# A gate by tanh, mixing products moved between evictions, and constant products on TensorE

**Trace summary.** One profiled execution on the slowest core, in us unless ns is written; L12 is line 12 of the kernel. 1 busy time (PEld: TensorE's weight loads), 2 busy tenths in 40 slices (PEclk: granted clock), 3 DMA queues, 4 the chain that ended last, 5 costly groups with the idle time before them and its releaser, 6 DMA issues.

```text
span 1295.7 us, 22155 instructions
## 1 busy us (share of the span) xinstructions
PE 1115.6 (86%) x8162; PEld 839.6 (65%) x8163; DVE 822.6 (63%) x1639; ACT 591.4 (46%) x1031; POOL 432.0 (33%) x486
## 2 busy tenths in 40 slices
PE   5768789898699978879889989788589999999996
PEld 3557688787578867768778878787444444444443
DVE  6999979999999999979989978212501000000000
ACT  3566656675666666666666655422011111111110
POOL 1234435444445544345444533422021111111111
PEclk7578779989889999879899969989689999999998
DMA  6700010100100111000000000001914441441010
GB/s 147 216 19 20 19 26 16 42 20 19 32 19 20 31 25 26 1 14 2 13 1 14 2 13 2 7 7 64 351 55 158 156 157 35 164 165 32 32 40 4
DMA packets 81737, 70.84 MB, mean 55 GB/s; under 512 B 61991, under 2 KB 61991, under 8 KB 81642
## 3 DMA queue, kind: packets, MB, share of 16 engines
q1 hardware_dynamic: 77586, 58.26, 14.5%
q0 software_dynamic: 4000, 11.28, 2.7%
q10 hardware_dynamic: 56, 0.02, 0.0%
HBM read 60.08 MB, written 11.27 MB: 55 GB/s over the span
## 4 chain that ended last, share of the span: by engine, by line
PE 64%; ACT 13%; DVE 10%; issue 5%; POOL 5%; SPq 1%; DMA 1%; ACTq 0%; POOLq 0%; DVEq 0%
PE SIX L1195 12%; PE PM L1089 11%; PE PM L1211 10%; PE PM L1086 8%; PE SIX L1041 7%; PE SIX L1027 4%; DVE TOP L820 4%; DVE BIG L830 4%; PE SIX L1012 4%; POOL BIG L511 3%; ACT BIG L632 3%; ACT BIG L644 2%; PE SIX L1211 2%; ACT MT L665 2%; ACT BIG L638 2%
## 5 line engine op out<-in xcount | busy, mean ns | idle before, releaser
L820 DVE MAX8 TOP<-BIG 128x8 f32<-128x576 f32 x576 | 406.2, 742 | 46.9 <-ACT BIG L638 46.8
L830 DVE MATCH_REPLACE8 BIG<-TOP,BIG 128x576 f32<-128x576 f32 x432 | 316.0, 736 | 0.0
L511 POOL TENSOR_TENSOR BIG<-BIG 128x576 f32<-128x576 f32 x144 | 200.0, 1410 | 99.2 <-ACT BIG L627 97.7
L1089 PE MATMUL PM<-XM,WMIX 128*128 128x192 f32 (+3 forms) x1440 | 228.1, 314 | 5.2 <-ACT XROW L705 3.0
L1089 PEld LDWEIGHTS PM<-XM,WMIX 128*128 128x128 f32 x1440 | 208.1, 201 | 11.0 <-ACT XROW L705 3.2
L960 DVE TENSOR_SCALAR WMIX<-SIX 128x512 f32<-128x512 f32 x22 | 15.2, 691 | 271.4 <-PE SIX L1195 271.4
L1195 PE MATMUL SIX<-BIG,WMIX 128*128 x352 | 161.5, 602 | 5.2 <-ACT WMIX L757 4.4
L1086 PE MATMUL PM<-KSQ,WMIX 128*128 128x192 f32 (+3 forms) x960 | 155.6, 320 | 9.3 <-ACT LG L709 5.7
L1027 PE MATMUL SIX<-C,BIG 128*128 128x128 f32 x576 | 97.9, 306 | 68.7 <-ACT BIG L632 67.3
L1086 PEld LDWEIGHTS PM<-KSQ,WMIX 128*128 128x128 f32 x960 | 142.4, 206 | 13.5 <-ACT LG L709 5.7
L1041 PE MATMUL SIX<-BIG 128*64 128x65 f32 x2880 | 116.7, 245 | 25.7 <-ACT BIG L644 25.7
(11 more groups left out here) (127 smaller groups left out, 1025.7 us busy)
## 6 DMA issues: line engine op xcount, KB each, us to landing
BIG<-in_moe_w SPq DMA_DIRECT2D x16, 2048.0 KB, 13.3
x_rows<-XROW SPq DMA_DIRECT2D x24, 192.0 KB, 2.1
BIG<-in_k SPq DMA_DIRECT2D x32, 128.0 KB, 2.5
BIG<-in_q SPq DMA_DIRECT2D x32, 128.0 KB, 2.6
BIG<-in_v SPq DMA_DIRECT2D x32, 128.0 KB, 2.4
WMIX<-in_moe_w_k SPq DMA_DIRECT2D x1, 2048.0 KB, 9.3
WMIX<-in_moe_w_v SPq DMA_DIRECT2D x1, 2048.0 KB, 17.0
WMIX<-in_moe_w_r SPq DMA_DIRECT2D x1, 1024.0 KB, 11.4
```

Of the source, the lines that this page charges most:

```text
L511: nc.gpsimd.tensor_tensor(P[:, t, :], SC[n % 3][:, t, :], P[:, t, :], ALU.subtract).then_inc(sub_done, 1)
L820: nc.vector.max(TOP[:, n % 2, t, 8 * r:8 * r + 8], src[:, t, :]).then_inc(top, 1)
L830: nc.vector.match_replace(WK[:, t, :], TOP[:, n % 2, t, 8 * r:8 * r + 8], src[:, t, :], NEG).then_inc(top, 1)
L1089: last = nc.tensor.matmul(o, (wk if kind == "k" else wr)[:, c, f * 128:(f + 1) * 128], XM[:, at % 2, "kr".index(kind), c, 0:n], start=(c = ...
```

**Timings so far.**

| what | before |
|---|---|
| median of 3 runs | 1297.38 us (1286.59 to 1297.42) |
| profiled execution, its own time | 1297.47 us |
| its span | 1295.7 us |
| TensorE busy | 1115.6 us (86%) |
| VectorE busy | 822.6 us (63%) |
| ScalarE busy | 591.4 us (46%) |
| GpSimd busy | 432.0 us (33%) |
| attention steps | from the start to about 820 us |
| from 900 us to the end | router's end and experts, TensorE busy 357 of 396 us |

**Reference program.**

```python
# batch 4, 8 heads, 576 tokens, head size 64; model 512, hidden 1024
scores = q @ k.T / sqrt(64)
kth = np.partition(scores, -32, axis=-1)[..., -32:-31]
scores = np.where(scores >= kth, scores, -1e9)
attn = exp(scores - max(scores)); attn = attn / (sum(attn) + 1e-9)
x = attn @ v                                   # heads side by side: (4, 576, 512)

x_prev = x shifted by one token, zero first
xk = mu_k * x + (1 - mu_k) * x_prev
xr = mu_r * x + (1 - mu_r) * x_prev
k = maximum(xk @ w_k, 0)
r = 1 / (1 + exp(-(xr @ w_r)))                 # the gate
x = r * (k * k @ w_v)

logits = x @ w_gate; local = sigmoid(x @ w_local)
# each token goes to its best expert, or stays with its predecessor's
out = p[e] * (maximum(x @ w1[e], 0) @ w2[e])
```

**Change tried.** The gate is 0.5 * tanh(x / 2) + 0.5, tanh on ScalarE and the rest in one operation on GpSimd; VectorE has no part in it. Batches 1 and 2 are cut into four blocks, as batch 0 is. Mixing units run ahead of the copy of the turned tiles (place A, two at most) and ahead of the copy of the outputs (place B, one at most), where they ran at the end of a step, three or, in the last batch, four at most. GpSimd's operations follow the new order, and its `denominators` comes after the mixing. Chunk transposes (X) may run one step earlier. A new function `idle` puts products of constants, whose result nothing reads, into a place whose jobs fill less than 2.2 us (A) or 0.9 us (B, C) by the schedule's costs.

```diff
--- before.py
+++ after.py
@@ -51,10 +51,8 @@
 
 BLOCKS = []
 for _b in range(B):
-    if _b == 0:
+    if _b < B - 1:
         _cuts = [(0, 128, 0), (128, 256, 1), (256, 384, 2), (384, 576, 4)]
-    elif _b < B - 1:
-        _cuts = [(0, 192, 1), (192, 384, 2), (384, 576, 4)]
     else:
         _cuts = [(513, 576, 4), (0, 128, 0), (128, 256, 1), (256, 384, 2), (384, 513, 3)]
     BLOCKS += [(_b, _t0, _t1 - _t0, _b * CPB + _c) for _t0, _t1, _c in _cuts]
@@ -82,6 +80,12 @@
     return [f for f in range(CH) if last[f] == i]
 
 
+def overwritten(q):
+
+    c = q % CPB
+    return [i for i, (b, t0, n, _) in enumerate(BLOCKS) if b == q // CPB - 1 and t0 < min((c + 1) * 128, S) + 1 and t0 + n >= c * 128]
+
+
 
 
 
@@ -95,9 +99,10 @@
 
 
 ROOM = {"A": 2.9, "B": 1.4, "C": 1.5}
+BUSY = {"A": 2.2, "B": 0.9, "C": 0.9}
 ENDS = {"A": 2, "B": 1, "C": 2}
+UNITS = [(w, c) for w in range(2) for c in range(DC)]
 KQ_FIRST = [(kind, g, 0) for g in range(2) for kind in "KQT"]
-UNITS = [(w, c) for w in range(2) for c in range(DC)]
 
 
 def schedule():
@@ -110,7 +115,7 @@
         ready = g - 2 if g < PAIRS else (g // PAIRS - 1) * SPB + 3 * (g % PAIRS) + 4
         todo += [(kind, g, 0, ready) for kind in "KQT"]
     for q in range(B * CPB):
-        todo.append(("X", q, 0, chunk_end(q) + 3))
+        todo.append(("X", q, 0, chunk_end(q) + 2))
     for i, (b, t0, n, q) in enumerate(BLOCKS):
         for kind, total in (("k", FC), ("r", DC), ("v", DC)):
             todo += [(kind, i, x, 0) for x in range(packed(i, total)[1])]
@@ -122,11 +127,13 @@
     rank = {"K": 0, "Q": 0, "T": 0, "X": 1, "l": 2, "g": 2, "v": 2, "r": 2, "k": 2}
     todo.sort(key=lambda j: (rank[j[0]],))
 
-    def available(job, k):
+    def available(job, k, place):
 
         kind, at, x, ready = job
-        if k < ready:
+        if k < ready or kind == "X" and k == ready and place != "C":
             return False
+        if kind == "X":
+            return all(mixed.get((i, w, c), k) < k for i in overwritten(at) for w, c in UNITS)
         if kind in "kr":
             w = 0 if kind == "k" else 1
             before = at == 0 or all(("v", at - 1, y) in finished for y in range(packed(at - 1, DC)[1]))
@@ -146,7 +153,7 @@
             ends = ENDS[place] if k <= NSTEPS else 99
             while ends > 0 and (room > 0 or k > NSTEPS) and (started or todo):
                 if started is None:
-                    job = next((j for j in todo if available(j, k)), None)
+                    job = next((j for j in todo if available(j, k, place)), None)
                     if job is None:
                         break
                     todo.remove(job)
@@ -170,18 +177,18 @@
                         squared[job[1], job[2]] = at
                     if job[0] == "v":
                         scaled[job[1], job[2]] = at
-        free = 3 if k < NSTEPS - SPB else 4 if k <= NSTEPS else 2 * DC
-        for i, (b, t0, n, q) in enumerate(BLOCKS):
-            for w, c in UNITS:
-                if free and (i, w, c) not in mixed and drained.get(("X", q, 0), k + 1) <= k and all(
-                        finished.get((kind, i - 2, x), (k + 1, ""))[0] <= k
-                        for kind, total in ((("k", FC),) if w == 0 else (("r", DC),))
-                        for x in range(packed(i - 2, total)[1] if i > 1 else 0)):
-                    mixed[i, w, c] = k
-                    units.setdefault(k, []).append((i, w, c))
-                    free -= 1
-            if any((i, w, c) not in mixed for w, c in UNITS):
-                break
+        for place, free in (("A", 2), ("B", 1)) if k <= NSTEPS else (("A", 2 * DC), ("B", 0)):
+            for i, (b, t0, n, q) in enumerate(BLOCKS):
+                for w, c in UNITS:
+                    if free and (i, w, c) not in mixed and drained.get(("X", q, 0), k + 1) <= k and all(
+                            finished.get((kind, i - 2, x), (k + 1, ""))[0] <= k
+                            for kind, total in ((("k", FC),) if w == 0 else (("r", DC),))
+                            for x in range(packed(i - 2, total)[1] if i > 1 else 0)):
+                        mixed[i, w, c] = k
+                        units.setdefault((k, place), []).append((i, w, c))
+                        free -= 1
+                if any((i, w, c) not in mixed for w, c in UNITS):
+                    break
         k += 1
         assert k < 2 * NSTEPS
     return order, fill, evict, units, max(k, NSTEPS + 2) + 1
@@ -192,7 +199,7 @@
 NJOBS = len(JOBS)
 OUT_AT = {j: k for (k, _), js in EVICT.items() for j in js}
 OUT_AT.update((j, 0) for j in range(len(KQ_FIRST)))
-MIX_ORDER = [u for k in sorted(MIX_AT) for u in MIX_AT[k]]
+MIX_ORDER = [u for at in sorted(MIX_AT) for u in MIX_AT[at]]
 MIX_PLACE = {u: n for n, u in enumerate(MIX_ORDER)}
 
 
@@ -376,7 +383,7 @@
         tr_done, pt_ready = sem("tr_done"), sem("pt_ready")
         pv_done, o_ready, den_done, rc_done, norm_done = sem("pv_done"), sem("o_ready"), sem("den_done"), sem("rc_done"), sem("norm_done")
         job_done, job_out = sem("job_done"), sem("job_out")
-        mt_done, mix_done, ksq_done, one_done, sig_done, x1_done = sem("mt_done"), sem("mix_done"), sem("ksq_done"), sem("one_done"), sem("sig_done"), sem("x1_done")
+        mt_done, mix_done, ksq_done, sig_done, x1_done = sem("mt_done"), sem("mix_done"), sem("ksq_done"), sem("sig_done"), sem("x1_done")
         w_in = [sem(f"w_in{i}") for i in range(WSLOTS)]
         w_ready, init_out = sem("w_ready"), sem("init_out")
         route, route_pe, ex_done, seq_in = sem("route"), sem("route_pe"), sem("ex_done"), sem("seq_in")
@@ -546,13 +553,12 @@
                 wait(pool, job_out, j + 1)
                 nc.gpsimd.tensor_tensor(ks, ks, ks, ALU.mult).then_inc(ksq_done, 1)
 
-            def add_one(j):
+            def halve(j):
 
                 _, i, _ = JOBS[j]
-                n = BLOCKS[i][2]
-                fs = slices_of(JOBS[j])
+                sg = SG[:, slices_of(JOBS[j])[0]:slices_of(JOBS[j])[-1] + 1, 0:BLOCKS[i][2]]
                 wait(pool, job_out, j + 1)
-                nc.gpsimd.tensor_scalar(SG[:, fs[0]:fs[-1] + 1, 0:n], SG[:, fs[0]:fs[-1] + 1, 0:n], 1.0, None, ALU.add).then_inc(one_done, 1)
+                nc.gpsimd.tensor_scalar(sg, sg, 0.5, 0.5, ALU.mult, ALU.add).then_inc(sig_done, 1)
 
             def gate(j):
 
@@ -561,26 +567,33 @@
                 ds = slices_of(JOBS[j])
                 x1 = X1T[:, ds[0]:ds[-1] + 1, t0:t0 + n]
                 wait(pool, job_out, j + 1)
-                wait(pool, sig_done, i + 1)
+                wait(pool, sig_done, count_to("r", last_job("r", i)))
                 nc.gpsimd.tensor_tensor(x1, x1, SG[:, ds[0]:ds[-1] + 1, 0:n], ALU.mult).then_inc(x1_done, 1)
+
+            def products(k, place):
+                for j in EVICT.get((k, place), []):
+                    if JOBS[j][0] == "k":
+                        squares(j)
+                    if JOBS[j][0] == "r":
+                        halve(j)
+                    if JOBS[j][0] == "v":
+                        gate(j)
 
             for k in range(NSLOTS):
                 if 0 < k <= NSTEPS:
                     subtract(k - 1)
-                for place in PLACES:
-                    for j in EVICT.get((k, place), []):
-                        if JOBS[j][0] == "k":
-                            squares(j)
-                        if JOBS[j][0] == "r":
-                            add_one(j)
-                        if JOBS[j][0] == "v":
-                            gate(j)
+                products(k, "C")
+                products(k, "A2")
                 if k - 2 in SEEN:
                     normalize(k - 2)
+                products(k, "A3")
+                for u in MIX_AT.get((k, "A"), []):
+                    add_mix(*u)
+                products(k, "B")
+                for u in MIX_AT.get((k, "B"), []):
+                    add_mix(*u)
                 if k - 1 in SEEN:
                     denominators(k - 1)
-                for i, w, c in MIX_AT.get(k, []):
-                    add_mix(i, w, c)
 
 
             pool.wait_ge(route, ROUTE["list"])
@@ -677,10 +690,8 @@
                                          ACT.Copy).then_inc(job_out, 1)
                 elif kind == "X":
                     c = at % CPB
-
-                    for i, (_, t0, n, _) in enumerate(BLOCKS):
-                        if BLOCKS[i][0] == at // CPB - 1 and t0 < min((c + 1) * 128, S) + 1 and t0 + n >= c * 128:
-                            wait(act, mix_done, max(MIX_PLACE[i, w, d] for w, d in UNITS) + 1)
+                    for i in overwritten(at):
+                        wait(act, mix_done, max(MIX_PLACE[i, w, d] for w, d in UNITS) + 1)
                     if c < FULL:
                         nc.scalar.activation(XT[:, :, 1 + c * 128:1 + (c + 1) * 128], bank[:, :].rearrange("p (d x) -> p d x", d=DC),
                                              ACT.Copy).then_inc(job_out, 1)
@@ -696,7 +707,7 @@
                     elif kind == "r":
```

(32 more changed lines are left out.)

**Forecast.** It took VectorE's top-32 search to set the pace of the 72 attention steps. It wrote 1297 - 44 - 12 - 3 + 4 = 1238 us, likely between 1220 and 1260, with a chance of 0.91 for faster by over 1%.

**Effect.** The edit saved 4.5% of the run time.

The changed kernel takes 1232.55 us (median of 4 runs, 1231.2 to 1244.54), the kernel before 1296.81 us (4 runs, 1286.59 to 1297.42). The ratio is 0.9548, with a 95% interval of 0.9486 to 0.961: faster. (Two of the seven runs of the second set count as slow; without them its median is 1281.2 us.) So the gain is 64 us in its own set, and 49 to 55 us against those sets.

What follows compares the result with a forecast made beforehand.

Steps and rivals of the forecast that it cites:

- The reciprocals: VectorE's search stage in the attention steps: tanh removes ten sigmoid reciprocals, and all 44 us come off the time.
- ScalarE's tanh costs what its exponential did: Gate on ScalarE: tanh should cost the same as the exponential it replaces, so no time is added.
- The clock and the places of the mixing: Attention steps: constant products raise TensorE's early clock, mixing products fill ScalarE's waits; 12 us gained for both together.
- Behind the attention: After the attention steps: removing the two reciprocals there is worth about 3 us.
- 4 us lost: Debit: 16 more mixing units, and places where constant products run into a ready chain, cost 4 us.
- The way to a slower kernel: TensorE's queue: constant products hold back turns and scores, a step takes 0.9 us more, about 1360 us; slower: chance 0.04.
- The sum: Whole kernel: the terms written as 1297 - 44 - 12 - 3 + 4 = 1238 us.

Runs made afterwards that it cites:

- the second set: The last three follow-up experiments, run on another chip with the unchanged kernel before beside them, which took 1286.2 us there (median).
- those sets: The two sets of follow-up experiments, on two chips, in which the unchanged kernel before had medians of 1287.9 and 1286.2 us.

**Why the time came out as it did.**

**The main cause.** The kernel fell by 49 to 64 us because the chain through TensorE and ScalarE was shortened in several places, not because VectorE was relieved. The largest part is the products of constants, which raise TensorE's granted clock: by medians they gave 17 us alone (1270.56 against 1287.9 us; 11 us against those runs of the kernel before that had the higher clocks), and leaving them out of the changed kernel cost 23 us (1255.4 against 1232.55 us). Putting the mixing products back to the end of ScalarE's step, with GpSimd's additions and with the same schedule, cost 13 us (1245.41 us). The new cuts of two batches gave 12 us (1250.88 against 1263.23 us). Tanh gave 7 us alone (1281.11 against 1287.9 us) and 6 us in the changed kernel (1238.22 us without it), neither clear of what the clock does from run to run. Alone or added in turn, 17, 7, 12 and 13 make 49 of some 55 us. The rest is earlier chunk transposes, the split of the units over two places, and the remainder of GpSimd's new order, which no run took apart.

**The reciprocals: the step that failed.** The forecast read that VectorE sets the pace of the attention steps (busy 196.64 of 200 us) and said "I take all 44 us off the time" for the reciprocals that tanh takes away. The direction was right, the size six times too large. With tanh alone, VectorE's wait for scores ahead of the search grew from 46.9 to 74.4 us, and another small operation took 7.5 us more. Of the 7 us itself most is the clock: six runs of the kernel before at mean clocks of 0.914 to 0.920 took 1281.5 us by their median, and tanh alone, at 0.912 to 0.921, took 1281.1 us. Putting 56 us of reciprocals back into the changed kernel cost 6 us by the medians. The profiles of the two kernels alone would hide this. Up to the last search operation (MAX8) they differ by 45.7 us, VectorE waits 54.7 us in one and 53.7 in the other, and the reciprocals there are 46.0 us. But in the changed kernel the time that the reciprocals freed turned into waits, and the other parts of the change shortened the steps. A busy share of 98% did not mean that the next engine had room. TensorE was busy for 171.59 us of the same 200 us. In the chain of work that ended last, five lines of TensorE held 37% against VectorE's 27%, and 57% once VectorE was relieved. The Trainium skill, Perfetto Trace Analysis, section "Identifying the Most-Contended Engine", takes the engine with the highest occupancy as the one to optimise first. By that rule VectorE comes first here; this case's runs say that its relief is worth little, because a second chain was nearly as long.

**ScalarE's tanh costs what its exponential did: right.** An eviction of 128x512 took 589 ns with the exponential and 589 ns with tanh alone. The profile has one table load of 1.3 us, at the start, before and after. The Trainium skill, ScalarE: Activation LUTs, section "Table sets: the hidden batching unit", lists exp and tanh in one set, and the trace agrees: no switch is seen.

**The clock and the places of the mixing: right in mechanism, far too small.** The forecast gave the two together 12 us, from VectorE's idle time in an early stretch (12.2 us). They measured 17 to 23 us for the constant products and 13 us for the places. For the places it had ScalarE wait less and reach the scores sooner. It does, but TensorE has not made them yet: ScalarE's wait ahead of their copy grew from 51.6 to 87.7 us. The early clock did rise from 0.74 to 0.97. What the sum left out is that a quicker TensorE also shortens the waits of the later steps. With the constant products alone the 2880 matmuls with V took 226 ns each in place of 245, and VectorE's wait ahead of the search fell over all steps from 46.9 to 30.4 us. I had priced only the first 200 us, and by the idle time of one engine, not by the length of a step. The Trainium skill, TensorE: Matmul & The Clock Gate, section "What's actually happening", says that the gate is set by how busy the array has been recently. The windows agree: with products added in the gaps, TensorE busy 154.27 instead of 132.62 of 167 us, the granted clock came near its upper level of 2.4 GHz.

**Behind the attention: forecast 3 us, measured 18.** The forecast looked there for two reciprocals only; the trace has four of them behind the last MAX8. With tanh alone that stretch stayed at 91 us, so their removal gave next to nothing. What shortened it is the schedule. The cuts took 86 of 699 matmuls out of it, and 7 us off it (92.8 to 85.9 us, at a lower clock). The whole change took 101 matmuls out, with 11.3 us of TensorE time, besides 7 us of waits. The forecast had the finer cuts on the debit side, within "4 us lost" for 16 more mixing units. They cost ScalarE some units, and they let products start earlier, in gaps of the steps. That the cuts alone gave 12 us shows that the sign was wrong.

**The way to a slower kernel did not come.** The constant products were to hold back turns and scores. In every pair that differs by them alone the kernel with them is faster, by 17 to 23 us: in the kernel before, with tanh added to it (1263.23 against 1281.11 us), and in the changed kernel.

**The sum.** The terms as the forecast writes them do not give 1238: 1297 - 44 - 12 - 3 + 4 is 1242 us. Either number lies near the measured 1232.55 us by luck: one term that was 37 us too high and several that were too low cancelled.

**What to carry to other kernels.**

Before you take the work of a busy engine off the time, ask how long a step would be without that engine: add up the chain through the others, and read how much of the chain that ended last each engine holds. An engine that is 98% busy can hide a second chain that is nearly as long: here 44 us of its work were worth 7 us at most. In an in-order queue, put work that is not urgent ahead of the instruction that waits for another engine, not behind it; here that gave 13 us. And in a job schedule, count what is left over behind the last step for each variant, since a finer cut can move work from the tail into gaps at hardly any cost.

**What the runs showed that was not expected.**

- Products of constants whose results nothing reads gave more than any other single part: 17 us alone and 23 us in the changed kernel. They are not free for TensorE: with them alone its busy time grew from 1115.6 to 1141.8 us, and in the changed kernel from 1099.1 to 1114.4 us. Since the other products ran faster, that is less than what they took themselves. This is their group in the changed kernel, from 0 to 800 us:

```profile
L1120 PE MATMUL SIX<-C 128*128 128x128 f32 x528 | 73.8, 284 | 0.0
```

  The trace has two matmul records for each product, so there are 264 of them here; the kernel before, with them alone, has 317. All other products of the changed kernel together take 1114.4 - 73.8 = 1040.6 us, 75 us less than before the change and 58.5 us less than without the constant products.
- A new wait: the changed kernel asks for the small reciprocal one round earlier in the search, and GpSimd makes its input later, behind the mixing. VectorE waits 26 us for it up to 770 us (3.5 us before, up to 820 us). GpSimd's order is not what makes it: with the mixing put back behind that input VectorE waits 26.7 us. Of two kernels that both mix at the end of the step, with tanh, the new cuts and the constant products, the one that asks for the reciprocal in the old place waits 0.5 us there and 55.2 us ahead of the search; the other waits 26.7 and 33.5 us. That is 56 and 60 us in all, so most of the wait only moved. What the earlier place costs was not tried by itself.
- A large part of the kernel before's spread goes with the granted clock. Its runs at a mean clock of 0.904 took 1296 to 1298 us, those at 0.916 to 0.920 took 1280 to 1282 us.
